# Second expert product and output tiles in three column parts instead of two halves

### What does this kernel compute?

```python
slot_input = (d.T @ x).reshape(E, S_per_e, D)
for e in range(E):
    h = np.maximum(slot_input[e] @ w1[e], 0.0)
    slot_out[e] = h @ w2[e]
slot_out = slot_out.reshape(n_slots, D)
...
return c @ slot_out          # c: 2304 x 32, softmax over the slots
```

### Which lines change?

The 512 columns are cut into parts of 256, 128 and 128 (`OUT_COLS`). The weights keep their two halves in the ring; a product for the second or third part reads one half of a tile's columns. Each part has its own sums of the groups (`SUM_BANKS`), its own slot outputs and its own 18 output tiles. The output tiles have the four `H_BANKS` in turn instead of six banks. `ob` has nine places as before, but lies behind eight ring slots. The stores of the first part stay at two tiles each; those of the other parts carry four tiles (two `ob` places), with one of two at the end.

```diff
@@ -85,7 +85,7 @@
     NRING, NOB = 11, 9
     ring, = overlay(("ring", [P, NRING, 4 * EF], F32))
-    ob, = overlay(("ob", [P, NOB, 2, DM], F32))
+    _, ob = overlay(("early_slots", [P, 8, 4 * EF], F32), ("ob", [P, NOB, 2, DM], F32))
     x = sb("x", [P, NCH, PB, CH])
@@ -167,7 +167,9 @@
     d_w = [sem(f"d_w{i}") for i in range(NST)]
     d_spare = sem("d_spare")
     d_e = [[sem(f"d_e{i}_{half}") for half in range(2)] for i in range(NRING)]
-    d_out = [[sem(f"d_out{i}_{half}") for half in range(2)] for i in range(NOB)]
+    OUT_COLS = (slice(0, DM // 2), slice(DM // 2, 3 * DM // 4), slice(3 * DM // 4, DM))
+    OUT_ROUNDS = (tuple((r, r + 1) for r in range(NROUND)),) + 2 * (tuple((r, min(r + 2, NROUND)) for r in range(0, NROUND, 2)),)
+    d_out = [[sem(f"d_out{part}_{n}") for n in range(len(OUT_ROUNDS[part]))] for part in range(3)]
     d_totals, d_inverse = sems("d_totals d_inverse")
     d_sums = [sem(f"d_sums{i}") for i in range(2)]
@@ -398,15 +400,22 @@
     def last_rows_bank(j):
         return psum[:, Y_BANKS[j % 2], :]
-    SO_BANKS = (Y_BANKS[3], Y_BANKS[1])
-    OUT_BANKS = H_BANKS + (Y_BANKS[0], Y_BANKS[2])
-    OUT_BATCH = 2
-
-    def so_bank(half):
-        return psum[:, SO_BANKS[half], 0:DM // 2]
-
-    def out_bank(half, i):
-        return psum[:, OUT_BANKS[(half * (NT // P) + i) % 6], 0:DM // 2]
+    SUM_BANKS = ((Y_BANKS[0], Y_BANKS[2]), (Y_BANKS[1], Y_BANKS[3]), (Y_BANKS[0], Y_BANKS[2]))
+    SO_BANKS = (Y_BANKS[3], Y_BANKS[1], Y_BANKS[3])
+    NTILE = NT // P
+    assert NOB == NROUND
+
+    def width(part):
+        return OUT_COLS[part].stop - OUT_COLS[part].start
+
+    def sum_of_expert(part, gr):
+        return psum[:, SUM_BANKS[part][gr], 0:width(part)]
+
+    def so_bank(part):
+        return psum[:, SO_BANKS[part], 0:width(part)]
+
+    def out_bank(part, i):
+        return psum[:, H_BANKS[(part * NTILE + i) % 4], 0:width(part)]
     CT_GROUPS = (range(0, 4), range(4, NCT))
@@ -592,16 +601,15 @@
             for t in range(4):
                 load_expert_weights(n, t)
-        for half in range(2):
-            cols = slice(half * DM // 2, (half + 1) * DM // 2)
-            for r in range(NROUND):
-                sp.wait_ge(s_fa, NROUND * half + r + 1)
-                sp.wait_ge(s_fd, NROUND * half + r + 1)
-                sp.dma_start(out[2 * P * r:2 * P * (r + 1), cols].rearrange("(k t) n -> t k n", k=2),
-                             ob[:, r % NOB, :, cols]).then_inc(d_out[r % NOB][half], 16)
-        for half in range(2):
-            for k in range(NOB):
-                sp.wait_ge(d_out[k][half], 16 * len(range(k, NROUND, NOB)))
+        for part in range(3):
+            for n, (first, end) in enumerate(OUT_ROUNDS[part]):
+                sp.wait_ge(s_fa, NROUND * part + end)
+                sp.wait_ge(s_fd, NROUND * part + end)
+                sp.dma_start(out[2 * P * first:2 * P * end, OUT_COLS[part]].rearrange("(i t) n -> t i n", t=P),
+                             ob[:, first:end, :, OUT_COLS[part]].rearrange("p r k n -> p (r k) n")).then_inc(d_out[part][n], 16)
+        for part in range(3):
+            for n in range(len(OUT_ROUNDS[part])):
+                sp.wait_ge(d_out[part][n], 16)
     @block.tensor
@@ -934,40 +942,39 @@
                                               ident[:, :])
                 ins.then_inc(s_H, 1)
-        def layer2(gr, half, part, tiles):
-            if half == 0 and part == 0:
+        def layer2(gr, cols, part):
+            if cols == 0 and part == 0:
                 pe.wait_ge(s_hT, 2 * gr + 2)
-            for t in tiles:
-                at, landed, _ = expert_tile(second_piece(gr, half, part), t)
+            half, at = OUT_COLS[cols].start // (DM // 2), OUT_COLS[cols].start % (DM // 2)
+            for t in range(4):
+                to, landed, _ = expert_tile(second_piece(gr, half, part), t)
                 pe.wait_ge(*landed)
-                wp = at.rearrange("p (e n) -> p e n", e=4)
+                wp = to.rearrange("p (e n) -> p e n", e=4)
                 for j in range(4):
-                    ins = mm(psum[32 * j:32 * j + SE, Y_BANKS[2 * gr + half], 0:DM // 2],
+                    ins = mm(sum_of_expert(cols, gr)[32 * j:32 * j + SE, :],
                              (hidT0, hidT1)[gr][:, 4 * part + t, 32 * j:32 * j + SE],
-                             wp[:, j, :], start=(part == 0 and t == 0), stop=(part == 1 and t == 3))
-            if part == 1 and t == 3:
+                             wp[:, j, at:at + width(cols)], start=(part == 0 and t == 0), stop=(part == 1 and t == 3))
+            if part == 1:
                 ins.then_inc(s_x2, 1)
-        def slot_outputs(half, gr):
-            if half == 0 and gr == 0:
+        def slot_outputs(cols, gr):
+            if cols == 0 and gr == 0:
                 pe.wait_ge(d_sel, 16)
-            pe.wait_ge(s_sow, 2 * half + gr + 1)
-            ins = mm(so_bank(half)[0:3 * NS, :], sel[:, gr, :], so_wide[:, gr, half * DM // 2:(half + 1) * DM // 2],
-                     start=(gr == 0), stop=(gr == 1))
+            pe.wait_ge(s_sow, 2 * cols + gr + 1)
+            ins = mm(so_bank(cols)[0:3 * NS, :], sel[:, gr, :], so_wide[:, gr, OUT_COLS[cols]], start=(gr == 0), stop=(gr == 1))
             if gr:
                 ins.then_inc(s_SO, 1)
-        def outputs(half, chunks):
-            pe.wait_ge(s_so, half + 1)
+        def outputs(cols, chunks):
+            pe.wait_ge(s_so, cols + 1)
             for c in chunks:
                 for j in range(3):
                     i = 3 * c + j
-                    n = half * (NT // P) + i
-                    if n >= 6:
-                        pe.wait_ge((s_fa, s_fd)[n % 2], (n - 6) // 2 + 1)
+                    n = cols * NTILE + i
+                    if n >= 4:
+                        pe.wait_ge((s_fa, s_fd)[n % 2], (n - 4) // 2 + 1)
                     rows = slice(NS * j, NS * j + NS)
-                    mm(out_bank(half, i), cT[rows, c, :], so[rows, half * DM // 2:(half + 1) * DM // 2],
-                       start=True, stop=True).then_inc(s_fo, 1)
+                    mm(out_bank(cols, i), cT[rows, c, :], so[rows, OUT_COLS[cols]], start=True, stop=True).then_inc(s_fo, 1)
         for part in range(3):
             layer1(0, part)
@@ -977,24 +984,33 @@
         hidden_transposed(0)
         for part in range(1, 4):
             layer1(1, part)
-        layer2(0, 0, 0, range(4))
+        layer2(0, 0, 0)
         hidden_transposed(1)
-        layer2(0, 0, 1, range(4))
-        layer2(1, 0, 0, range(4))
+        layer2(0, 0, 1)
+        layer2(1, 0, 0)
         slot_outputs(0, 0)
-        layer2(1, 0, 1, range(4))
-        layer2(0, 1, 0, range(4))
+        layer2(1, 0, 1)
+        layer2(0, 1, 0)
         slot_outputs(0, 1)
-        layer2(0, 1, 1, range(4))
-        outputs(0, range(0, OUT_BATCH))
-        layer2(1, 1, 0, range(4))
-        outputs(0, range(OUT_BATCH, 2 * OUT_BATCH))
+        layer2(0, 1, 1)
+        outputs(0, range(0, 2))
+        layer2(1, 1, 0)
+        outputs(0, range(2, 4))
         slot_outputs(1, 0)
-        layer2(1, 1, 1, range(4))
-        outputs(0, range(2 * OUT_BATCH, 2 * OUT_BATCH + 1))
+        layer2(1, 1, 1)
+        outputs(0, range(4, 5))
+        layer2(0, 2, 0)
         slot_outputs(1, 1)
-        outputs(0, range(2 * OUT_BATCH + 1, NCH))
-        outputs(1, range(NCH))
+        layer2(0, 2, 1)
+        outputs(0, range(5, 6))
+        layer2(1, 2, 0)
+        outputs(1, range(0, 2))
+        slot_outputs(2, 0)
+        layer2(1, 2, 1)
+        outputs(1, range(2, 3))
+        slot_outputs(2, 1)
+        outputs(1, range(3, 6))
+        outputs(2, range(0, 6))
     @block.scalar
@@ -1234,21 +1250,23 @@
         read_token_weights(0)
         token_exp(LAST)
         read_token_weights(1)
-        def write_out(half, rounds):
-            cols = slice(half * DM // 2, (half + 1) * DM // 2)
+        def write_out(cols, rounds):
             for r in rounds:
-                act.wait_ge(s_fo, half * (NT // P) + 2 * r + 1)
-                if r >= NOB:
-                    act.wait_ge(d_out[r % NOB][half], 16 * (r // NOB))
-                act.copy(ob[:, r % NOB, 0, cols], out_bank(half, 2 * r)).then_inc(s_fa, 1)
-
-        act.wait_ge(s_SO, 1)
-        act.copy(so[:, 0:DM // 2], so_bank(0)[0:3 * NS, :]).then_inc(s_so, 1)
-        write_out(0, range(NROUND - 1))
-        act.wait_ge(s_SO, 2)
-        act.copy(so[:, DM // 2:DM], so_bank(1)[0:3 * NS, :]).then_inc(s_so, 1)
-        write_out(0, range(NROUND - 1, NROUND))
-        write_out(1, range(NROUND))
+                act.wait_ge(s_fo, cols * NTILE + 2 * r + 1)
+                act.copy(ob[:, r, 0, OUT_COLS[cols]], out_bank(cols, 2 * r)).then_inc(s_fa, 1)
+
+        def read_slot_outputs(cols):
+            act.wait_ge(s_SO, cols + 1)
+            act.copy(so[:, OUT_COLS[cols]], so_bank(cols)[0:3 * NS, :]).then_inc(s_so, 1)
+
+        read_slot_outputs(0)
+        write_out(0, range(0, 8))
+        read_slot_outputs(1)
```

(34 more changed lines are left out.)

### What did one profiled run look like?

One profiled execution on the slowest core, in us unless ns is written; L12 is line 12 of the kernel. 1 busy time (PEld: TensorE's weight loads), 2 busy tenths in 40 slices (PEclk: granted clock), 3 DMA queues, 4 the chain that ended last, 5 costly groups with the idle time before them and its releaser, 6 DMA issues.

```text
span 877.7 us, 18210 instructions
## 1 busy us (share of the span) xinstructions
PE 856.1 (98%) x7468; PEld 720.8 (82%) x7468; DVE 523.2 (60%) x746; ACT 417.0 (48%) x872; POOL 347.5 (40%) x238
## 2 busy tenths in 40 slices
PE   5999999999999999999999999999999999999997
PEld 3677777777777777778999999999999999999733
DVE  6778888887888888847644444434434434443423
ACT  3677677777666667684423223233222332322303
POOL 3978899998899998991000000000000000000000
PEclk9999999999999999999999999999999999999999
DMA  7212222422243122035302002000000000576998
GB/s 236 73 57 82 83 82 84 118 83 83 84 129 101 59 65 62 2 122 169 96 2 72 1 1 96 1 1 1 1 1 1 1 1 1 216 240 217 321 366 295
DMA packets 55763, 81.37 MB, mean 93 GB/s; under 512 B 7296, under 2 KB 41344, under 8 KB 55680
## 3 DMA queue, kind: packets, MB, share of 16 engines
q1 hardware_dynamic: 55680, 80.20, 27.6%
HBM read 75.33 MB, written 4.87 MB: 91 GB/s over the span
## 4 chain that ended last, share of the span: by engine, by line
PE 89%; DVE 4%; issue 3%; POOL 2%; DMA 0%; ACT 0%; POOLq 0%; ACTq 0%; DVEq 0%
PE psum L723 14%; PE psum L795 8%; PE psum L777 8%; PE psum L796 8%; PE psum L797 8%; PE psum L778 8%; PE psum L779 8%; PE psum L662 3%; PE psum L702 3%; PE psum L707 3%; PE psum L709 3%; PE psum L705 2%; DVE mx L1276 2%; PE psum L945 2%; PE psum L922 2%
## 5 line engine op out<-in xcount | busy, mean ns | idle before, releaser
L1060 ACT ACTIVATE pt<-psum 128x576 f32<-128x576 f32 x288 | 166.9, 654 | 39.2 <-PE psum L710 35.4
L1276 DVE TENSOR_REDUCE mx<-psum 128x2 f32<-128x1024 f32 x128 | 153.3, 1218 | 46.3 <-PE psum L663 46.2
L723 PE MATMUL psum<-pt,vs 128*64 128x288 f32 x1152 | 147.2, 409 | 0.9 <-ACT pt L1060 0.5
L1482 DVE TENSOR_SCALAR gf<-gf 128x384 f32<-128x384 f32 x96 | 34.5, 360 | 181.9 <-ACT gf L1196 181.9
L1196 ACT ACTIVATE gf<-psum 128x384 f32<-128x384 f32 x96 | 47.2, 492 | 193.5 <-PE psum L779 192.9
L795 PE MATMUL psum<-gh,W 128*128 128x384 f32 x384 | 131.4, 342 | 0.0
L723 PEld LDWEIGHTS psum<-pt,vs 128*64 128x64 f32 x1152 | 80.2, 137 | 62.0 <-issue 6.7
L796 PE MATMUL psum<-gl,W 128*128 128x384 f32 x384 | 128.4, 334 | 0.0
L797 PE MATMUL psum<-gh,W 128*128 128x384 f32 x384 | 128.4, 334 | 0.0
L777 PE MATMUL psum<-xh,W 128*128 128x384 f32 x384 | 128.4, 334 | 0.0
L779 PE MATMUL psum<-xh,W 128*128 128x384 f32 x384 | 128.3, 334 | 0.0
(11 more groups left out here) (170 smaller groups left out, 1990.8 us busy)
## 6 DMA issues: line engine op xcount, KB each, us to landing
ring<-in_w SPq DMA_DIRECT2D x62, 512.0 KB, 5.5
vs<-in_v SPq DMA_DIRECT2D x16, 576.0 KB, 4.9
kraw<-in_kT SPq DMA_DIRECT2D x15, 576.0 KB, 3.8
qraw<-in_qT SPq DMA_DIRECT2D x15, 576.0 KB, 3.7
out<-ob SPq DMA_DIRECT2D x18, 256.0 KB, 3.0
wst<-in_w_in SPq DMA_DIRECT2D x16, 256.0 KB, 2.8
wst<-in_w_out SPq DMA_DIRECT2D x16, 256.0 KB, 3.5
wst<-inverse_out SPq DMA_DIRECT2D x6, 288.0 KB, 4.5
```

What stands on the lines that cost most here:

```text
L723: ins = mm(psum[64 * s:64 * s + 64, o_bank(h), 0:HALF], vs[:, p % NB, s, kt * D:(kt + 1) * D], pt[:, i % NPT, s, :], start=(kt == 0), stop ...
L1060: act.activation(pt[:, i % NPT, :, :], t_pair(h, kt)[:, :, 0:HALF], ACT.Exp, scale=SCALE).then_inc(s_exp, 1)
L1276: dve.tensor_reduce(mx[:, b, u // 2, :, u % 2], unit_pair(unit), AX.X, ALU.max).then_inc(s_red, 1)
```

### How fast was the old version?

| what | value |
|---|---|
| median of three runs | 879.21 us |
| the profiled execution's own time | 879.47 us |
| its span in the profile | 877.7 us |
| TensorE matmul busy | 856.1 us (98%) |
| VectorE busy | 523.2 us (60%) |
| ScalarE busy | 417.0 us (48%) |
| chain that ended last: TensorE's share | 89% |
| output stores | 18 of 256 KB, median 3.0 us from issue to landing |

### What happened to the run time?

About level: a run takes 0.50% more time than it did.

The changed kernel takes 883.98 us (median; 883.25 to 884.12), the kernel before 879.35 us in the same comparison. The ratio is 1.0050, with a 95% interval of 1.0038 to 1.0063: 4.6 us slower. The span grows from 877.7 to 882.0 us. Up to 852.5 us the two traces run alike, the changed one 0.14 us ahead; the whole difference arises behind that.

A forecast was written before the change was run, and what follows sets the result against it. Four PSUM banks were to bound the last tiles at about 310 GB/s, below the stores' rate: block near 870, 5.7 us of tiles, last copy near 876.5, about 3 us more, span near 880; predicted 881.2 us, range 876.9 to 883.2.

The forecast's parts named there:

- the time at which TensorE reaches the last block of output tiles: Before the last 27 narrow tiles: TensorE starts that block near 870 us instead of 866.90.
- the one pace that it held for all 27 tiles of that block: Last block: 0.21 us a tile on four banks throughout, so its 27 narrow tiles take 5.7 us.
- The last copy: End of the last block: the final copy out of PSUM ends near 876.5 us, against 872.02 before.
- Four banks set the pace of the last tiles: Output tiles: 0.52 us to the copy, 0.28 for it, 0.85 a cycle; four banks give 0.21 us a tile.
- 1.4 us of more tiles: Before the last block: TensorE does 18 wide and 9 narrow tiles instead of 15 wide, 1.4 us more.
- 1.5 us of stalls: Before the last block: the batches of six tiles stall on four banks for some 1.5 us.
- the earlier first tiles: Start of the output: the first tiles come some 1.8 us earlier, from half a product part less for two parts.
- no gain at the first stores survives: End of the kernel: the last tile comes later than before, so the earlier first stores bring no gain.
- the first sag: Stores from about 860 us: bandwidth sags to 135 to 340 GB/s; earlier tiles should fill this.
- The way named for the other side: Output tiles: overlapping copies, 0.13 us a narrow tile, unbroken stores from 860, time 876.5 us; chance of faster 0.24.

### Why was the prediction wrong: the direction held, the size did not?

The prediction was slower, 881.2 us with a range up to 883.2; the kernel took 883.98. Two of its steps failed. The first is the time at which TensorE reaches the last block of output tiles, forecast near 870 us: it was 871.70. The second is the one pace that it held for all 27 tiles of that block: from 874.3 us TensorE's clock was at half. The last copy, forecast near 876.5 us, ended at 879.14: of these 2.6 us the late start is 1.7, and the clock about 1.1 by the estimate below, together a little more than the whole.

**The main cause, as the runs split it.** Three steps lead from the kernel before to the changed one. Narrow tiles and their stores alone, on six banks: 879.87 us against 879.25, 0.6 us more, with an interval that still holds no change. With that the product in three parts, its order of work, the new place of `ob` and four banks for the earlier tiles: 881.93 us, another 2.1 us. With that four banks for the last 27 tiles too: 883.98 us, another 2.05 us. So two things make the measured outcome, in about equal shares: four PSUM banks are too few for the last tiles, and the product in three parts, with its order of work, brings TensorE to the last block too late. That second share appears without any narrow output tile: the product in three parts with wide tiles, the last 18 of them on six banks, took 881.94 us. It was not taken apart further, except that six banks for the first 15 tiles as well took away little (881.59 us); in the trace no copy to `ob` waits for anything but its matmul. The first share has the fall of the clock in it, since the clock was 1.00 to the last tile with six banks; whether the four banks made it fall is not shown.

**Four banks set the pace of the last tiles: right, and right in size at full clock.** The prediction took 0.52 us from matmul to copy and 0.28 us for a narrow copy, called that a cycle of 0.85 us (the two make 0.80; it does not name the rest), and had 0.21 us a tile on four banks. Measured was a cycle of 0.87 us for four tiles, 0.22 us a tile. That the cycle is the bound, and not the engines, shows in its length, which stays the same when banks are added: with six banks in the last block 0.87 us for six tiles, 0.145 us each. Wide tiles show the same: about 1.2 us for six in the kernel before (0.20 us a tile, where the copying engines are just as long), 1.21 us for four when it was given only four (0.30 us each; 880.96 us).

**Missed: the clock.** The prediction held one pace for all 27 tiles. From 874.3 us the granted clock was 0.50, the level of 1.2 GHz, and four tiles took 1.17 instead of 0.87 us. For the last 15 tiles that is 15/4 x 0.30, an estimate of 1.1 us. With six banks in the block the clock was 1.00 to the last tile. Why it fell stays open: giving TensorE a transpose behind every pair of tiles did not hold the clock up (it fell in the window of 880 to 882 us, with the trace's matmul records busy throughout) and made the kernel slower, 889.84 us; and the kernel before with narrow tiles on six banks shows a mean clock of 0.57 in a window in which TensorE was busy all the time (the stretch, its length, busy us and count of matmuls, loads, VectorE, ScalarE and GpSimd, then the clock, DMA share and GB/s):

```profile
872.00:873.00 1.00, 1.00 (x13) 1.00 (x13) 0.85 (x3) 0.75 (x3) 0.00 (x0) 0.57 1.15 347
```

**Wrong in size: when TensorE reaches the last block.** The prediction said near 870 instead of 866.90, from 1.4 us of more tiles and 1.5 us of stalls. It was 871.70, 4.8 us later than before. The chains of waits add up; first the kernel before, then the changed one (start us, us, what; one kind of piece each, where several are alike):

```profile
857.47 1.84 PE psum L945 x32
859.30 1.07 PE psum L969 x12
...
863.28 0.60 PE psum L955 x2
...
866.97 4.31 PE psum L969 x39
```

```profile
856.47 0.99 PE psum L954 x32
857.46 1.05 PE psum L977 x8
...
858.54 0.79 PE psum L977 x4
...
862.20 0.39 PE psum L964 x2
...
868.20 0.47 PE psum L977 x6
868.67 0.26 ACT ob L1256
...
868.97 0.55 PE psum L977 x4
...
871.33 0.45 PE psum L964 x2
```

From 853.2 us to the block, by kind of work, in us:

| work | before | after | more |
|---|---|---|---|
| product parts | 3.57 + 3 x 1.84 = 9.09 | 2.71 + 7 x 0.99 = 9.64 | 0.55 |
| slot outputs | 3 x 0.60 = 1.80 | 0.60 + 3 x 0.39 + 0.45 = 2.22 | 0.42 |
| output tiles and their waits | 2 x 1.07 + 0.64 = 2.78 | 2 x 1.87 + 2 x 0.64 + 1.32 + 0.43 = 6.77 | 3.99 |
| sum | 13.67 | 18.63 | 4.96 |

The sum is 0.14 us more than the delay of the block, since the changed trace was that much ahead at 853 us.

The stalls in the two batches of six were 2 x (1.87 - 1.07) = 1.6 us, near the 1.5 forecast. Half a product part took 0.99 us and not 0.92, and a slot output of half the width 0.39 us and not 0.30; the prediction had no term for either, 0.97 us in sum. And the early tiles were mis-sized: three more wide ones took 0.64 us, nine narrow ones 1.32 + 0.43 = 1.75 us with their waits, 2.4 us where the prediction had 1.4. Its own paces, 3 x 0.20 + 9 x 0.21, would have given 2.5.

**Why a later block costs more than it saves.** In four kernels the stores set the end. There it can be worked out as the start of the last block, plus its bytes at the rate that the bus held, plus a little over 2 us:

| kernel | block starts | bytes in it, rate | sum | full-rate stores end | rest |
|---|---|---|---|---|---|
| before | 866.9 | 2.75 MB, 384 GB/s | 874.1 | 876.6 | 2.5 |
| before, narrow tiles | 866.8 | 0.39 MB, 384, and 2.36 MB, 345 | 874.7 | 877.2 | 2.5 |
| three parts, wide tiles | 871.0 | 2.36 MB, 384 | 877.1 | 879.3 | 2.2 |
| changed, six banks in the last block | 871.9 | 1.77 MB, 345 | 877.0 | 879.2 | 2.2 |

The starts are from the timelines, the ends from the slices of GB/s. The change takes 0.98 MB, 2.6 us of stores, out of the last block and delays the block by about 5 us. In the changed kernel itself the tiles come too slowly even for the bus, which is the other 2 us.

**Right: the earlier first tiles are lost.** The first tiles came 1.85 us earlier, as predicted (1.8), and the prediction said that no gain at the first stores survives. The reason it gave, that the last tile comes later, is what the bus shows. The early stores did fill the first sag, as the prediction hoped: at 864.6 us 0.69 MB more had moved since 853 us than before, 1.8 us at 384 GB/s, although the first five stores took 3.8 to 4.8 us to land, beside the last weights (2.5 to 2.9 us for the first three in the kernel before). But from there the stores waited for tiles, and at 871.1 us the lead was gone. Nor did faster early batches gain much: with six banks for them too, TensorE's loads waited 1.12 us for the last expert weights, which landed near 862.5 us as in the changed kernel, and the time was 881.59 us, hardly less than with four (881.93).

**The way named for the other side** was that narrow tiles would cost 0.13 us and the stores run unbroken from 860. With six banks the tiles did cost 0.145 us, but the stores ran unbroken only from 874.0, since the tiles before them wait behind the product.

### What carries over to other kernels?

A ring of PSUM banks has a cycle, from a matmul's start to the end of the copy that frees its bank; tiles per us are banks over cycle, as long as no engine is slower. Halving a tile does not halve its cycle (1.2 us wide, 0.87 us narrow here), so smaller tiles want more banks, not fewer: reckon it before cutting a tile or giving banks away. And where stores drain at the end, compare for each piece of work moved ahead of the last block what it delays that block with what it saves the bus; a lead from earlier first stores counts only if tiles keep coming until the end (here 0.69 MB at 864.6 us, nothing at 871.1).

### What did the runs show of the hardware that was not expected?

Stores with rows of 512 bytes held 345 GB/s, stores with rows of 1,024 bytes 384 GB/s, each without a gap for some 5 us or more, with 128 to 256 KB a store: 10% less for the short rows. The Trainium skill, "DMA: Bandwidth & Descriptors", section "Why small descriptors are slow (HBM only)", gives a fixed overhead of about three cycles for each packet beside its 32-byte beats; by that an estimate is 16 of 19 cycles against 32 of 35, 8% less, and the trace agrees in kind, with 10%. The Trainium skill, "DMA: Bandwidth & Descriptors", section "Specifications", names 512 bytes as the least transfer for line rate; by this case's runs 512 bytes is still below it, 345 against 384 GB/s.

TensorE's clock fell to half, from the level of 2.4 GHz to that of 1.2, inside the last block of output tiles in five kernels: in the changed one at 874.3 us, with 0.98 of 1.30 us busy before it; in two with records without a gap (narrow tiles in the kernel before: 0.57 on the mean of 872 to 873 us with 1.00 of 1.00 us busy; the transposes: 0.96 on the mean of 880 to 882 us with 2.00 of 2.00 us busy, then 0.50); and late in the block in the changed kernel with six early and six late banks (0.57 on the mean of 875 to 876 us) and, with wide tiles only, in the kernel before on four banks (0.66 on the mean of 874 to 875 us). In three others, the kernel before, the changed one with six banks in the last block alone and the one with wide tiles behind three parts, it was 1.00 until the tiles were done. In these runs the busy share in the records does not tell whether the clock will hold.
